# Score products of stacked halves: a step's fp32 product becomes one fp32r product per head, from the second batch on

## The chip, the cores and the metric

The kernel runs on one core of a Trainium2 chip. The metric is the time of one execution on the device, in microseconds (us). Before the change it is 457.97 us, the median of three runs (457.73 to 460.65).

## The reference, cut to what matters

```python
def _attn_ref(q, k, v, i_gate, f_gate, o_gate):      # 4 batches, 8 heads, 768 tokens, 40 wide
    for t in range(S):
        m_new = np.maximum(f_gate[:, :, t] + m, i_gate[:, :, t])
        f_stab = np.exp(f_gate[:, :, t] + m - m_new)
        i_stab = np.exp(i_gate[:, :, t] - m_new)
        C = f_stab[..., None, None] * C + i_stab[..., None, None] * np.einsum('bhd,bhe->bhde', vt, kt)
        n = f_stab[..., None] * n + i_stab[..., None] * kt
        h_tilde = np.einsum('bhde,bhe->bhd', C, qt)
        denom = np.maximum(np.abs(np.einsum('bhd,bhd->bh', n, qt)[:, :, None]), 1.0)
        y[:, :, t] = o * h_tilde / denom             # o is the sigmoid of o_gate

def _moe_ref(x, w_tok1, w_tok2, w_ch1, w_ch2):       # x: 4 x 768 x 320
    h = np.maximum(x.transpose(0, 2, 1) @ w_tok1, 0.0) @ w_tok2
    u = x + h.transpose(0, 2, 1)
    return u + np.maximum(u @ w_ch1, 0.0) @ w_ch2
```

## The kernel before

The attention is done in chunks of 128 tokens: six chunks for each batch `ba`, and in each chunk three **steps** of 3, 3 and 2 heads. Step `m` (0 to 17) of a batch is chunk `m // 3`, group `m % 3`. A step multiplies keys by queries into one PSUM bank (`step_scores`), DVE multiplies that with the decays (`scores`, L851), and the product with the values follows two steps later (`step_values`). Beside that, a state of 40 x 41 for each head is carried from chunk to chunk (`step_state` on PE, `state` on DVE).

The dense layers of a batch `b` are three stages: two token products with transposes between them (here the **head stage**), then 24 **slots**. In a slot PE runs `hidden(slot)` (8 products of 384 columns) and `project(slot - 1)` (9 products of 320 columns). Between the two stands one attention step of the next batch: for b = 0 step `slot - 3`, for b = 1 and 2 step `slot + 2`, steps 0 and 1 lying in the head stage. So attention of batch 1, 2 and 3 is spread over the slots of batch 0, 1 and 2, and the slots of batch 3 hold none. `attention` goes on to step number 23, since values, division and output of a chunk come later than its scores.

All fp32 data that must keep its precision is split. The dense layers hold a high and a low half in fp32r and add three products (high x high, high x low, low x high). The scores are an exception: they are plain fp32 products of one block of keys (`kd`, 3 heads x 40 rows on 120 partitions) with a block-diagonal arrangement of queries (`qz`, 384 columns), so a step needs one product. Each fp32 product stands in the trace as two records.

Each engine's order is written out by hand. In a slot, with step `m`:

- PE: `hidden(slot)`, `step_scores(m)`, `step_state(m - 1)`, `step_values(m - 2)`, `project(slot - 1)`. The last waits for the low half `h_lo` of the slot before (`h2_lo`).
- ACT: `h_hi` of the slot (L755), the exponentials of step m + 1 (L613), `p_high(m)` (L623, waits for DVE's `scores(m)`). Where m + 1 begins a chunk, the exponentials come behind `p_high(m)` and are followed by the query decays (L595) and the values' high half (L599), all in `chunk_start`. Then `v_middle` (L603) in the first step of a chunk, and `x_high` (L647).
- DVE: `h_lo` of the slot (L974), `scores(m)` (L851), `state(m - 1)` (L881, L890), `p_low(m - 1)` (L860), once a chunk `values` (L901 to L912).
- POOL: `rest(m)` (L489, L491, waits for `p_high(m)`), and for each chunk the decay mask (L499), the scaled queries (L507), the weighted values (L517), two pieces of the values' split (L551, L556) and `x_low` (L521).
- SP issues nearly all loads, in a fixed order with waits for free buffers: for each chunk keys and queries for the scores (L316, L319), decays `gb` (L328), values `kv` (L341), query decays `gq` (L353), queries `qd` (L357); ahead of chunk 2 of a batch the output gate `x` (L368).

## Time and profile before

| | before |
|---|---|
| median of three runs | 457.97 us |
| the profiled execution | 460.83 us, its span 459.1 us |
| PE busy | 440.7 us (96%) |
| DVE busy | 259.1 us (56%) |
| ACT busy | 209.4 us (46%) |
| POOL busy | 209.1 us (46%) |
| DMA | 47.38 MB, mean 103 GB/s |

The shares are means over stages with different loads: the slots that hold attention steps (about 80 to 155, 180 to 245 and 286 to 351 us) use all engines, the slots of batch 3 (from 390 us) use PE nearly alone. The time between two rows of one kind in the timeline (its first column is the start) says more than their durations, since consecutive instructions of an engine overlap by some 0.1 us.

### The profile page before, as it was taken

The page shows a single profiled execution, that of the slowest core. Times are in us where ns is not written, and L with a number is a line of the kernel's source. Part 1 is how long each engine was busy: PE and PEld are TensorE (multiplying, and loading weights), DVE is VectorE, ACT ScalarE, POOL GpSimd, SP SyncE. Part 2 cuts the span into 40 slices and gives each one's busy share as a digit, 9 for nine tenths or more (in the row PEclk, how much of TensorE's full clock was granted, in tenths as well). Part 3 has the DMA queues.
Part 4 walks back from the last instruction along what each step waited for, and adds up shares of the span by engine and source line. Part 5 has one row for each costly group of instructions (what it writes and reads, how often), then busy time and mean ns, then how long its engine had stood idle before and what let it go on. Part 6 is the DMA issues. An engine that isn't in the chain of part 4 may idle for free.

```text
span 459.1 us, 9511 instructions
## 1 busy us (share of the span) xinstructions
PE 440.7 (96%) x3463; PEld 407.9 (89%) x3463; DVE 259.1 (56%) x592; ACT 209.4 (46%) x517; POOL 209.1 (46%) x293
## 2 busy tenths in 40 slices
PE   7899989998999998999999998999999998999996
PEld 3587878998999997999999997899999997999996
DVE  8588965678865346776663236677674326222212
ACT  3665449665555247655552136755552213211120
POOL 7524410888886242988871204698883000000000
PEclk9899999999999999999999999999999999999999
DMA  7666991343344414544344013444410010000101
GB/s 215 191 172 192 348 256 39 104 115 129 95 134 136 140 44 115 148 127 131 127 152 141 1 44 87 144 135 140 126 60 1 1 43 1 0 2 0 45 1 43
DMA packets 36617, 47.38 MB, mean 103 GB/s; under 512 B 3357, under 2 KB 29083, under 8 KB 36571
## 3 DMA queue, kind: packets, MB, share of 16 engines
q1 hardware_dynamic: 35674, 45.76, 33.1%
q10 hardware_dynamic: 896, 1.02, 0.6%
q8 instruction: 28, 0.46, 0.4%
q14 instruction: 19, 0.15, 0.1%
HBM read 42.73 MB, written 4.03 MB: 102 GB/s over the span
## 4 chain that ended last, share of the span: by engine, by line
PE 83%; issue 6%; DVE 4%; ACT 3%; POOL 2%; DMA 1%; ACTq 0%; DVEq 0%; POOLq 0%
PE pC L1151 32%; PE pA L1222 7%; PE pA L1223 7%; PE pA L1224 7%; PE pS L1063 6%; PE pA L1151 5%; PE pY L1120 4%; PE pA L1226 3%; PE pA L1227 3%; PE pY L1099 2%; PE pN L1075 2%; DMA x<-o_gate_dram 1%; PE pA L1181 1%; POOL vw L517 1%; DVE pb L860 1%
## 5 line engine op out<-in xcount | busy, mean ns | idle before, releaser
L974 DVE SCALAR_TENSOR_TENSOR h_lo<-pA,h_hi 128x384 fp32r<-128x384 f32 x96 | 53.5, 557 | 148.0 <-ACT h_hi L755 147.9
L755 ACT ACTIVATE h_hi<-pA 128x384 fp32r<-128x384 f32 x96 | 46.9, 489 | 138.7 <-PE pA L1227 138.6
L1151 PE MATMUL pC<-wc_hi,h_hi 128*128 128x320 f32 x288 | 94.1, 327 | 0.8 <-DVE wc_lo L841 0.8
L1151 PE MATMUL pC<-wc_lo,h_hi 128*128 128x320 f32 x288 | 88.7, 308 | 0.0
L1151 PE MATMUL pC<-wc_hi,h_lo 128*128 128x320 f32 x288 | 88.5, 307 | 0.0
L489 POOL TENSOR_TENSOR gb<-gb,pb 128x384 f32<-128x384 f32 (+1 forms) x54 | 51.7, 957 | 65.7 <-ACT pb L623 65.4
L1222 PE MATMUL pA<-uT_hi,wc_hi 128*128 128x384 f32 x192 | 65.3, 340 | 1.9 <-DVE uT_hi L952 1.9
L1223 PE MATMUL pA<-uT_lo,wc_hi 128*128 128x384 f32 x192 | 64.7, 337 | 0.0
L1224 PE MATMUL pA<-uT_hi,wc_lo 128*128 128x384 f32 x192 | 64.3, 335 | 0.0
L1151 PEld LDWEIGHTS pC<-wc_hi,h_hi 128*128 128x128 f32 x288 | 54.0, 188 | 2.1 <-DVE h_lo L974 1.1
L1151 PEld LDWEIGHTS pC<-wc_lo,h_hi 128*128 128x128 f32 x288 | 54.2, 188 | 0.1
L1151 PEld LDWEIGHTS pC<-wc_hi,h_lo 128*128 128x128 f32 x288 | 54.0, 188 | 0.0
L613 ACT ACTIVATE gb<-gb,aT 128x128 f32<-128x128 f32 x144 | 47.6, 392 | 1.5 <-POOL gb L499 1.5
L1063 PE MATMUL pS<-qz,kd 120*128 120x384 f32 (+1 forms) x126 | 47.1, 454 | 0.0
L623 ACT ACTIVATE pb<-gb 128x384 bf16<-128x384 f32 (+1 forms) x54 | 26.4, 489 | 36.0 <-DVE gb L851 35.5
L860 DVE TENSOR_TENSOR pb<-gb,pb 128x384 bf16<-128x384 f32 (+1 forms) x54 | 38.6, 716 | 0.1
L1222 PEld LDWEIGHTS pA<-uT_hi,wc_hi 128*128 128x128 f32 x192 | 36.0, 187 | 3.0 <-DVE uT_hi L952 2.9
L521 POOL TENSOR_TENSOR x_lo<-x,x_hi 128x320 fp32r<-128x320 f32 x24 | 21.5, 896 | 33.4 <-ACT x_hi L647 33.4
L1224 PEld LDWEIGHTS pA<-uT_hi,wc_lo 128*128 128x128 f32 x192 | 36.0, 188 | 0.0
L1223 PEld LDWEIGHTS pA<-uT_lo,wc_hi 128*128 128x128 f32 x192 | 36.0, 188 | 0.0
L499 POOL TENSOR_SCALAR_AFFINE_SELECT gb<-gb 128x384 f32<-128x384 f32 (+1 forms) x54 | 29.8, 581 | 5.9 <-DMA gb<-g_dram 5.9
L851 DVE TENSOR_TENSOR gb<-pS,gb 128x384 f32<-128x384 f32 (+1 forms) x63 | 31.8, 504 | 1.1 <-PE pS L1063 0.8
(128 smaller groups left out, 885.0 us busy)
## 6 DMA issues: line engine op xcount, KB each, us to landing
gb<-g_dram SPq DMA_DIRECT2D x18, 512.0 KB, 4.0
kv<-kvN_dram SPq DMA_DIRECT2D x24, 324.0 KB, 4.1
kd<-kT_dram SPq DMA_DIRECT2D x24, 180.0 KB
qz<-qT_dram SPq DMA_DIRECT2D x72, 60.0 KB
out_dram<-u SPq DMA_DIRECT2D x24, 160.0 KB, 1.9
qd<-qT_dram SPq DMA_DIRECT2D x20, 180.0 KB, 2.6
gq<-g_dram SPq DMA_DIRECT2D x45, 60.0 KB
wc_raw<-w_ch_dram SPq DMA_DIRECT2D x6, 384.0 KB, 5.8
```

What stands on the lines that cost most here:

```text
L489: nc.gpsimd.tensor_tensor(tile, tile, pb[:, g, 0, 0:HEADS[g], :], ALU.subtract).then_inc(p_rest, 1)
L499: nc.gpsimd.affine_select(out=tile, in_=tile, compare_op=ALU.is_ge, fill=NEG, base=0, pattern=[[0, HEADS[g]], [1, L]], channel_multiplier= ...
L613: last = nc.scalar.activation(tile, tile, ACT.Exp, bias=aT[:, c, bass.ds(head, 1)])
L755: nc.scalar.activation(h2[0][:, slot % 2], pA[slot % 2][:, 0:HALF], ACT.Relu).then_inc(h2_hi, 1)
L851: nc.vector.tensor_tensor(tile, scores_bank(ba, m)[:, 0:n * L].rearrange("p (h t) -> p h t", h=n), tile, ALU.mult).then_inc(p_ready, 1)
L860: nc.vector.tensor_tensor(pb[:, g, 2, 0:n, :], gb[:, c % Q, GH * g:GH * g + n, :], pb[:, g, 1, 0:n, :], ALU.subtract).then_inc(p_split, 1)
L974: nc.vector.scalar_tensor_tensor(h2[1][:, slot % 2], pA[slot % 2][:, 0:HALF], 0.0, h2[0][:, slot % 2].bitcast(F32), ALU.max, ALU.subtract) ...
L1063: mm(scores_bank(ba, m)[:, 0:n * L], kd[0:n * D, r, g, :], qz[0:n * D, r, g, 0:n, :].rearrange("p h t -> p (h t)"), start=True, stop=True) ...
L1151: ins = mm(dst, a[p], b[q], start=first and n == 0, stop=last and n == 2)
L1222: mm(dst, wc1[0][:, t, f], uh[:, t, cols], start=t == 0, stop=False)
L1223: mm(dst, wc1[0][:, t, f], ul[:, t, cols], start=False, stop=False)
L1224: mm(dst, wc1[1][:, t, f], uh[:, t, cols], start=False, stop=False)
```

## The change

From batch 1 on, the scores of a head are one fp32r product of 128 columns over 120 rows, in which the three products of the halves are stacked: `kq` comes from the host with the key's and the query's 40 rows in the order 0:40, 0:24, 0:40, 24:40. ACT makes the high half of the whole tile (120 x 768, or x 512 for two heads) and DVE overwrites 40 rows of the keys and 40 other rows of the queries with their low half, two subtractions for a step. So rows 0 to 39 give key high x query low, rows 64 to 103 key low x query high, and the remaining 40 rows high x high. A step then has 3 (or 2) products in place of one.

The halves of step `k` are made ahead: in `attention(ba, m)` for step m + 2 (for m = 2 step m + 1, for m = 3 both), at the end of what DVE does for step m, and on ACT ahead of `x_high`. The last ones of a batch make the first three of the next. The first three of batch 1 are made by POOL, ahead of L551's counterpart in its first chunk. `kq_raw` and `kq_stack` have one buffer for each group.

On SP, `kd` and `qz` are loaded for batch 0 alone; then a chunk loads its decays, two steps of `kq` (360 KB each), the values, the third step, query decays and queries. The output gate of batch 1 is loaded ahead of chunk 1 of that batch (it was behind it). `gq` has two buffers in place of three from batch 1 on, and `qz`, `kd` and the gate's scratch tiles share their memory with `kq_raw`, `kq_stack`, `vb` and `pb`.

On PE, in a slot of batch 1 with a two-head step, before:

```order
L1227 MATMUL pA<-uT_hi,wc_lo 128x384
L1063 MATMUL pS<-qz,kd 128x256
L1075 MATMUL pN<-vw,kv 120x123
L1099 MATMUL pY<-st,qd 128x123
L1120 MATMUL pY<-vb,pb 128x41 x18
```

and now, with the three-head slot behind it:

```order
L1352 MATMUL pA<-uT_hi,wc_lo 128x384
L1186 MATMUL pS<-kq_stack 128x128 x2
L1198 MATMUL pN<-vw,kv 120x123
L1222 MATMUL pY<-st,qd 128x123
L1243 MATMUL pY<-vb,pb 128x41 x18
...
L1186 MATMUL pS<-kq_stack 128x128 x3
```

The place of the scores is the same; one fp32 product has become two or three fp32r products.

On ACT, in the slot whose step is the last of a chunk (two heads), before (L755 is `h_hi` of this slot and of the next):

```order
L755 ACTIVATE h_hi<-pA 128x384
L623 ACTIVATE pb<-gb 128x256
L613 ACTIVATE gb<-gb,aT 128x128 x3
L595 ACTIVATE gq<-gq 120x384
L599 ACTIVATE vb<-kv 128x328
L647 ACTIVATE x_hi<-x 128x320
L755 ACTIVATE h_hi<-pA 128x384
```

and now:

```order
L851 ACTIVATE h_hi<-pA 128x384
L709 ACTIVATE pb<-gb 128x256
L699 ACTIVATE gb<-gb,aT 128x128 x3
L679 ACTIVATE gq<-gq 120x384
L685 ACTIVATE vb<-kv 128x328
L735 ACTIVATE kq_stack<-kq_raw 120x768
L743 ACTIVATE x_hi<-x 128x320
L851 ACTIVATE h_hi<-pA 128x384
```

The high half of a later step (L735) stands behind the exponentials, the query decays and the values' high half of the next chunk.

On DVE, the slot with the middle step of a chunk and the beginning of the next one, before:

```order
L974 SCALAR_TENSOR_TENSOR h_lo<-pA,h_hi 128x384
L851 TENSOR_TENSOR gb<-pS,gb 128x384
L881 TENSOR_TENSOR stn<-pN,blocks 120x123
L890 SCALAR_TENSOR_TENSOR st<-st,gq,stn 120x123
L860 TENSOR_TENSOR pb<-gb,pb 128x384
L901 TENSOR_TENSOR x<-pY,x 128x320
L903 TENSOR_SCALAR den<-pY 128x8
L906 SCALAR_TENSOR_TENSOR den<-pY,den 128x8
L909 RECIPROCAL den<-den 128x8
L912 TENSOR_TENSOR x<-x,den 128x320
L974 SCALAR_TENSOR_TENSOR h_lo<-pA,h_hi 128x384
```

and now:

```order
L956 TENSOR_TENSOR pb<-gb,pb 128x384
L997 TENSOR_TENSOR x<-pY,x 128x320
L999 TENSOR_SCALAR den<-pY 128x8
L1002 SCALAR_TENSOR_TENSOR den<-pY,den 128x8
L1005 RECIPROCAL den<-den 128x8
L1008 TENSOR_TENSOR x<-x,den 128x320
L1030 TENSOR_TENSOR kq_stack<-kq_raw,kq_stack 40x384
L1032 TENSOR_TENSOR kq_stack<-kq_raw,kq_stack 40x384
L1083 SCALAR_TENSOR_TENSOR h_lo<-pA,h_hi 128x384
L947 TENSOR_TENSOR gb<-pS,gb 128x256
```

Two subtractions (L1030, L1032) now stand ahead of the `h_lo` of the next slot. There are 102 of them in the program, 2 for each of 51 steps.

The diff, cut to its core:

```diff
@@ program: constants and buffers
+FIRST_PREPARED = 3
+PREPARES_AT = 2
+TWO_AT = 3
+K_LOW, Q_LOW = slice(64, 64 + D), slice(0, D)
...
+        kq_raw = sb("kq_raw", [ROWS, NG, 2, GH, L])
+        kq_stack = sb("kq_stack", [ROWS, NG, 2, GH, L], F32R)
...
-        gq = sb("gq", [ROWS, Q, NG, L])
+        gq = sb("gq", [ROWS, R, NG, L])
...
+        def prepares(ba, m):
+            if m < PREPARES_AT:
+                return []
+            steps = [m + 1] if m < TWO_AT else [m + 1, m + 2] if m == TWO_AT else [m + 2]
+            n = STEPS + (FIRST_PREPARED if ba < B - 1 else 0)
+            return [later(ba, k) for k in steps if k < n and later(ba, k) >= FIRST_PREPARED]
@@ SP
+            def load_step(ba, m):
+                c, g = divmod(m, NG)
+                k = later(ba, m)
+                if k < NG:
+                    sp.wait_ge(s_mm, STEPS)
+                elif k < NG + FIRST_PREPARED:
+                    sp.wait_ge(kq_first, 2 * (k - NG + 1))
+                else:
+                    sp.wait_ge(kq_lo, 2 * (k - NG - FIRST_PREPARED + 1))
+                sp.dma_start(kq_raw[:, g], kq[ba - 1, c, :, g]).then_inc(kq_in[g], 16)
...
             def load_rest(ba, c):
-                if ba > 0:
-                    load_decays(ba, c)
                 load_values(ba, c)
+                load_step(ba, NG * c + 2)
                 if c > 0:
-                    load_inter(ba, c)
+                    load_query_decays(ba, c)
+                    load_queries(ba, c)
 
             def load_chunk(ba, c):
-                load_scores(ba, c)
+                load_two_steps(ba, c)
                 load_rest(ba, c)
...
-            for c in range(R):
-                load_chunk(1, c)
+            load_chunk(1, 0)
...
                     load_o(b + 1)
-                    for c in range(R, NC):
+                    for c in range(1 if b == 0 else R, NC):
                         load_chunk(b + 1, c)
@@ POOL, in the first chunk of batch 1
+            def prepare_first(m):
+                _, g = divmod(m, NG)
+                pool.wait_ge(kq_in[g], 16)
+                raw, stack = step_tiles(kq_raw, g), step_tiles(kq_stack, g)
+                nc.gpsimd.tensor_copy(kq_stack[:, g, :, 0:HEADS[g], :], kq_raw[:, g, :, 0:HEADS[g], :]).then_inc(kq_first_hi, 1)
...
@@ ACT, attention
                 if ba > 0 and m % NG == 0 and 0 <= m < STEPS:
                     v_middle(ba, m // NG)
+                for k in prepares(ba, m):
+                    step_high(k)
                 c = chunk_at(ba, m, 1)
...
+            def step_high(k):
+                g = k % NG
+                act.wait_ge(kq_in[g], 16 * (k // NG + 1))
+                act.wait_ge(s_mm, STEPS + k - NG + 1)
+                nc.scalar.activation(kq_stack[:, g, :, 0:HEADS[g], :], kq_raw[:, g, :, 0:HEADS[g], :],
+                                     ACT.Copy).then_inc(kq_hi, 1)
@@ DVE, attention
                 if c is not None and (ba > 0 or c > 0):
                     values(ba, c)
+                if ba > 0:
+                    for k in prepares(ba, m):
+                        step_low(k)
+
+            def step_low(k):
+                raw, stack = step_tiles(kq_raw, k % NG), step_tiles(kq_stack, k % NG)
+                dve.wait_ge(kq_hi, k - FIRST_PREPARED + 1)
+                nc.vector.tensor_tensor(stack[0][K_LOW], raw[0][K_LOW], stack[0][K_LOW].bitcast(F32),
+                                        ALU.subtract).then_inc(kq_lo, 1)
+                nc.vector.tensor_tensor(stack[1][Q_LOW], raw[1][Q_LOW], stack[1][Q_LOW].bitcast(F32),
+                                        ALU.subtract).then_inc(kq_lo, 1)
@@ PE, from batch 1 on (batch 0 keeps the product of before, as first_scores)
             def step_scores(ba, m):
-                c, g = divmod(m, NG)
-                k = STEPS * ba + m
-                n, r = HEADS[g], c % R
-                if g == 0:
-                    pe.wait_ge(qk_in[r], 16 * QK_DMAS * (ba * (NC // R) + c // R + 1))
-                held = 2 if ba == 0 else 1
-                if k >= held:
-                    pe.wait_ge(p_ready, k - held + 1)
-                mm(scores_bank(ba, m)[:, 0:n * L], kd[0:n * D, r, g, :],
-                   qz[0:n * D, r, g, 0:n, :].rearrange("p h t -> p (h t)"),
-                   start=True, stop=True).then_inc(s_mm, 1)
+                g = m % NG
+                k = later(ba, m)
+                if k < FIRST_PREPARED:
+                    pe.wait_ge(kq_first, 2 * (k + 1))
+                else:
+                    pe.wait_ge(kq_lo, 2 * (k - FIRST_PREPARED + 1))
+                pe.wait_ge(p_ready, STEPS + k)
+                for j in range(HEADS[g]):
+                    last = mm(scores_bank(ba, m)[:, j * L:(j + 1) * L], kq_stack[:, g, 0, j, :], kq_stack[:, g, 1, j, :],
+                              start=True, stop=True)
+                last.then_inc(s_mm, 1)
```

## Rows read from the trace of the kernel before

**Rows 1.** The page: busy us, share of the span, instructions of each engine.

```profile
PE 440.7 (96%) x3463; PEld 407.9 (89%) x3463; DVE 259.1 (56%) x592; ACT 209.4 (46%) x517; POOL 209.1 (46%) x293
```

**Rows 2.** Table of stretches: a steady one, with attention in every slot.

```profile
core 0: us, PE busy (x) PEld busy (x) DVE busy (x) ACT busy (x) POOL busy (x), PEclk, DMA share, GB/s
200.00:240.00 40.00, 40.00 (x377) 38.02 (x376) 28.37 (x71) 21.30 (x56) 32.67 (x44) 1.00 0.40 129
```

**Rows 3.** Timeline of PE, one chunk: start us, us, engine, line, tiles.

```profile
215.75 0.59 PE L1063 MATMUL pS<-qz,kd 80*128 80x256 f32 x2
216.19 0.37 PE L1075 MATMUL pN<-vw,kv 128*120 128x123 f32 x2
...
219.87 0.81 PE L1063 MATMUL pS<-qz,kd 120*128 120x384 f32 x2
220.51 0.30 PE L1075 MATMUL pN<-vw,kv 128*80 128x82 f32 x2
...
228.31 0.38 PE L1063 MATMUL pS<-qz,kd 80*128 80x256 f32 x1
```

**Rows 4.** Timeline of PE in batch 0: short fp32 products with 128 weight columns.

```profile
45.22 0.77 PE L1110 MATMUL pY<-kv,gb 128*128 128x41 f32 x6
45.82 0.89 PE L1063 MATMUL pC<-qz,kd 120*128 120x384 f32 x2
```

**Rows 5.** Timeline of PE in batch 1's slots: fp32r products of 384 columns.

```profile
222.77 0.34 PE L1222 MATMUL pA<-uT_hi,wc_hi 128*128 128x384 f32 x1
222.94 0.34 PE L1223 MATMUL pA<-uT_lo,wc_hi 128*128 128x384 f32 x1
```

**Rows 6.** Timeline of DVE, the same chunk.

```profile
216.47 0.56 DVE L974 SCALAR_TENSOR_TENSOR h_lo<-pA,h_hi 128x384 fp32r<-128x384 f32 x1 [0.27 <-ACT h_hi L755]
216.95 0.41 DVE L851 TENSOR_TENSOR gb<-pS,gb 128x256 f32<-128x256 f32 x1
...
217.96 1.04 DVE L860 TENSOR_TENSOR pb<-gb,pb 128x384 bf16<-128x384 f32 x1
220.59 0.56 DVE L974 SCALAR_TENSOR_TENSOR h_lo<-pA,h_hi 128x384 fp32r<-128x384 f32 x1 [1.59 <-ACT h_hi L755]
221.06 0.55 DVE L851 TENSOR_TENSOR gb<-pS,gb 128x384 f32<-128x384 f32 x1
...
222.39 0.41 DVE L860 TENSOR_TENSOR pb<-gb,pb 128x256 bf16<-128x256 f32 x1
224.88 0.56 DVE L974 SCALAR_TENSOR_TENSOR h_lo<-pA,h_hi 128x384 fp32r<-128x384 f32 x1 [2.08 <-ACT h_hi L755]
225.36 0.55 DVE L851 TENSOR_TENSOR gb<-pS,gb 128x384 f32<-128x384 f32 x1
...
228.00 0.75 DVE L912 TENSOR_TENSOR x<-x,den 128x320 f32<-128x320 f32 x1
```

**Rows 7.** Timeline of ACT, the same chunk.

```profile
217.40 0.42 ACT L623 ACTIVATE pb<-gb 128x256 bf16<-128x256 f32 x1 [0.96 <-DVE gb L851]
...
219.38 0.46 ACT L647 ACTIVATE x_hi<-x 128x320 fp32r<-128x320 f32 x1
222.40 0.48 ACT L603 ACTIVATE vb<-kv 128x328 bf16<-128x328 f32 x1 [0.23 <-POOL kv L551]
```

**Rows 8.** Durations of single lines: ns min/median/max, first and last start.

```profile
L588 ACT ACTIVATE wt_hi<-wt_raw x4: 830/848/852, 32.8 to 46.8; 128x768 fp32r<-128x768 f32 x4
L860 DVE TENSOR_TENSOR pb<-gb,pb x54: 408/552/1284, 83.4 to 352.3; 128x384 bf16<-128x384 f32 x36, 128x256 bf16<-128x256 f32 x18
```

**Rows 9.** Groups of the page: L860, with its mean ns.

```profile
L860 DVE TENSOR_TENSOR pb<-gb,pb 128x384 bf16<-128x384 f32 (+1 forms) x54 | 38.6, 716 | 0.1
```

**Rows 10.** Timeline of POOL, the same chunk.

```profile
217.90 0.68 POOL L489 TENSOR_TENSOR gb<-gb,pb 128x256 f32<-128x256 f32 x1 [0.48 <-ACT pb L623]
...
222.32 1.25 POOL L489 TENSOR_TENSOR gb<-gb,pb 128x384 f32<-128x384 f32 x1
```

**Rows 11.** Waits: who waited for whom, us in total, times, longest.

```profile
POOL gb L489 <- ACT pb L623: 65.4, 35, 10.3
```

More of the change, by code:

```diff
@@ L107, in program, with first @@
         wt1, wt2, wc1, wc2 = [[hi, lo] for hi, lo in zip(highs, lows)]
+        with ExitStack() as early:
+            def first(name, shape, dt=F32):
+                return early.enter_context(nc.sbuf_tensor(name, shape, dt))
+            qz = first("qz", [ROWS, R, NG, GH, L])
+            sums_row = first("sums_row", [NH, 2 * S])
+            carry_all = first("carry", [NH, S])
+            kd = first("kd", [ROWS, R, NG, L])
+            gp = first("gp", [3 * NH, S], BF16)
+            g_mid = first("g_mid", [NH, S], BF16)
+            eye = first("eye", [128, 128], BF16)
+            above = first("above", [128, L], BF16)
+            pick = first("pick", [3 * NH, NH], BF16)
+            pick_q = first("pick_q", [3 * NH, NG * GH, D], BF16)
+            gq_first = first("gq_first", [ROWS, NG, L])
+        kq_raw = sb("kq_raw", [ROWS, NG, 2, GH, L])
+        kq_stack = sb("kq_stack", [ROWS, NG, 2, GH, L], F32R)
+        vb = sb("vb", [128, 2, 3, H, E1], BF16)
+        pb = sb("pb", [128, NG, 3, GH, L], BF16)
         qd = sb("qd", [ROWS, R, NG, L])
[L110 to L111 removed]
         kv = sb("kv", [128, R, KV])
         vw = sb("vw", [128, 2, H, E1])
[L115 to L117 removed]
         gb = sb("gb", [128, Q, H, L])
[L119 to L120 removed]
+        gq = sb("gq", [ROWS, R, NG, L])
         st = sb("st", [ROWS, 2, NG, GH, E1])
@@ L163, in program, with gq_at, step_tiles @@
         pN = bank("pN")
+        def gq_at(ba, c):
+            if ba == 0:
+                return gq_first[:, :, :] if c % Q == R else gq[:, c % Q]
+            return gq[:, c % R]
+        def step_tiles(tensor, g):
+            return [tensor[:, g, side, 0:HEADS[g], :] for side in range(2)]
         def scores_bank(ba, m):
@@ L179, in program @@
         gb_in = [sem(f"gb_in{i}") for i in range(Q)]
-        gq_in = [sem(f"gq_in{i}") for i in range(Q)]
+        gq_in = [sem(f"gq_in{i}") for i in range(R)]
+        kq_in = [sem(f"kq_in{i}") for i in range(NG)]
+        kq_hi = sem("kq_hi")
+        kq_lo = sem("kq_lo")
+        kq_first_hi = sem("kq_first_hi")
+        kq_first = sem("kq_first")
         g_out = sem("g_out")
@@ L548, in attention @@
                         pool.wait_ge(v_weighed, (NC - 1) * ba + c + 1)
+                    if n == NC:
+                        for m in range(FIRST_PREPARED):
+                            prepare_first(m)
                     pool.wait_ge(v_hi, n - NC + 1)
@@ L1125, in attention @@
             def attention(ba, m):
-                if m < STEPS:
+                if m < STEPS and ba > 0:
                     step_scores(ba, m)
                 if ba == 0:
+                    if m < STEPS:
+                        first_scores(m)
                     if m in (1, 4):
@@ L1265, in rows, with stacked @@
         return np.ascontiguousarray(padded.reshape(B, NG, ROWS, NC, L).transpose(0, 3, 2, 1, 4))
+    def stacked(a):
+        order = np.r_[0:D, 0:64 - D, 0:D, 64 - D:D]
+        heads = np.concatenate([a[1:], np.zeros((B - 1, NG * GH - H, S, D), np.float32)], axis=1)
+        return heads.reshape(B - 1, NG, GH, NC, L, D).transpose(0, 3, 5, 1, 2, 4)[:, :, order]
     def by_partition(w, k):
```

105 lines of the change are left out of this document (60 added, 45 removed).

## The prediction

> **What bounds the kernel now.** I read the page's shares first, then the table of stretches, then one chunk's timeline on every engine. PE is busy 96% of the span, the others about half [rows 1]. A mean over stages hides what matters, so look at the stretch from 200 to 240 us, where every slot holds an attention step [rows 2]: PE 40.0 of 40 us, DVE 28.4 (71%), POOL 32.7 (82%), ACT 21.3 (53%), at a granted clock of 1.00. PE bounds it, but two engines are near. The chunk from 215.75 to 228.31 us takes 12.56 us for three slots [rows 3]. Over it DVE is idle for 1.59, 2.08 and 0.27 us, 3.94 in all, each time until ACT's `h_hi` comes [rows 6]. So DVE is used for 8.6 us of the 12.56. The reader should see two things: what PE can save, and that whatever is given to DVE has 3.9 us at most to hide in, less what PE saves.
>
> **PE's scores.** The product of a three-head step takes from 219.87 to 220.51, 0.64 us, that of a two-head step from 215.75 to 216.19, 0.44 us [rows 3]. No row shows an fp32r product of 128 columns. From below: fp32r products of 384 columns follow each other at 0.17 us [rows 5], so 128 columns would be 0.06 us if only columns counted. From above: the fp32 price, half of the 256-column step, 0.22 us for 128 columns. Between them stand six records with 41 columns and a full load of 128 weight columns, 0.60 us from 45.22 to 45.82, 0.10 us each [rows 4]; there the load sets the pace, and the new products load as much. I take 0.10. A three-head step then costs 0.30 (saves 0.34), a two-head step 0.20 (saves 0.24); a chunk saves 0.92 us, and 18 chunks 16.6 us, if PE stays the bound. A chunk would take 11.64 us.
>
> TensorE's page in the Trainium skill (TensorE: Matmul & The Clock Gate, Back-to-back issue gap) gives about 81 ns for each 128-column product in a stream of loads and products; by it the 16.6 us would be 19. Nothing below needs that.
>
> **DVE's subtractions.** Two for each of 51 steps, over 384 or 256 columns, both inputs in SBUF. L860 is of the same kind and widths: 0.55 us for 384 columns, 0.41 for 256 when nothing disturbs it [rows 8]. Instructions that follow each other overlap by about 0.08 us (the `h_lo` of 0.56 us starts 0.47 us ahead of the next instruction [rows 6]). So a pair is 0.47 + 0.55 = 1.02 us, for two heads 0.74. A chunk gets 2.8 us more. Alone that fits: 8.6 + 2.8 = 11.4, just under PE's 11.64. I do not think that it fits in practice, for two reasons.
>
> **First, the order.** A pair stands ahead of the next slot's `h_lo`, and waits for ACT's high half of the same step, which itself comes behind `p_high` and so behind DVE's scores of this slot. That closes a loop in each slot, from the end of `scores` to the end of the next. Laid out with the rows of the same chunk:
>
> - Two-head slot. Scores end at 216.95 + 0.41 = 217.36 [rows 6]. ACT then runs `p_high`, three exponentials, query decays and the values' high half, until `x_hi` starts at 219.38 [rows 7]. The new copy goes in front of that one; 768 columns are 0.84 us (L588 at 0.83 to 0.85 [rows 8]), so it ends at 220.22. The pair ends at 221.27; `h_lo` and scores of 384 columns (0.47 + 0.55) end at 222.29: 4.93 us.
> - First step of a chunk. Scores end at 221.61. ACT's `v_middle` ends at 222.80 less overlap [rows 7], the copy of 512 columns (two thirds of 0.84) at 223.36, the pair of 0.74 at 224.13, `h_lo` and scores at 225.15: 3.54 us.
> - Middle step. Scores end at 225.91, DVE's own work with the division ends at 228.75 [rows 6], the pair at 229.7, `h_lo` and scores of 256 columns (0.47 + 0.41) at 230.6: 4.7 us.
>
> Sum 13.2 us for a chunk, with the old blocking but none of the new, already over 12.56.
>
> **Second, POOL.** L860 has a mean of 716 ns [rows 9] against 0.50 undisturbed (two of 0.55 and one of 0.41). In the chunk it shows why: the L860 of 217.96 takes 1.04 us, having started 0.06 after POOL's L489 of 0.68 us [rows 10]; 0.49 too long. The one of 222.39 takes its 0.41, and it is POOL's L489 of 222.32 that is stretched, to 1.25 us. One of the two waits for the other. Six new subtractions a chunk, each delayed like an L860 on average (0.21 us), are 1.3 us. So I take **14.4 us for a chunk**, 0.6 us more than now for each slot.
>
> **Where that holds.** Steps 2 to 15 of each of three batches carry a full load: 42 slots by 0.6 are 25 us. In steps 16 and later of a batch PE and DVE both have less to do, and I cost the pairs there at nothing, covered by idle DVE. Steps 0 and 1 carry no pair and save PE 0.34 each: 2 us off in three batches. In batch 0 four of the slots also split weights on ACT and DVE, and there the pair adds its whole 1.0 us in place of 0.6: 1.8 us on. The sum is +25 us.
>
> **Other edits.** POOL's first three steps (a copy and two subtractions each) fall in its longest wait, 10.3 us ahead of its first `rest` of batch 1 [rows 11]; nothing, or a few tenths where they block DVE's weight pieces. The loads of a chunk grow from 360 to 1080 KB. Over 14.4 us that is 50 GB/s on top of 129, a DMA share of 0.40 becoming about 0.56 [rows 2], and a tile is asked for at least a slot ahead: nothing. Waits that SP gets for two `gq` buffers end when a chunk's state is added, two slots before the decays are read: nothing. The output gate is loaded sooner by what no longer stands ahead of it: at most some tenths of a us.
>
> The profiled execution takes 460.8 us, 2.9 above the median of 458.0. 460.8 + 25 = 486 for it, and **483 us** against the median.
>
> **The rivals.**
>
> 1. *The subtractions fit into DVE's gaps* and PE stays the bound: 11.64 us a chunk, 458 - 16.6 = 441 us. For it: the sum 11.4 above. Against it: the loop of the two-head slot (4.93 us where 3.9 are to be had), and that 82% of POOL's time is taken. It would need loop and blocking both to vanish. 8%.
> 2. *Loop without blocking.* 13.2 us a chunk or a little less, with gaps in POOL's work (it gets more of them as slots grow) letting the pairs through: 0.0 to 0.2 us a slot, less the 2 us of steps 0 and 1. 456 to 465 us; 17%, of which 10% within 1% of now.
> 3. *DVE and POOL alternate.* The two subtractions of a pair follow each other, so that a POOL instruction that waits for the first gets in ahead of the second. With four of six held up for a whole POOL instruction (32.67 us over 44 [rows 2], 0.74 us) the blocking is 3.0 us in place of 1.3, a chunk 16.1, a slot +1.2: 42 by 1.2 less 0.3, about +50, 505 us. It decides once POOL has work pending at both moments. 17%. The Trainium skill states this as a rule (SBUF — State Buffer, SBUF: two separate sides): whichever of a GpSimd instruction and a VectorE instruction with two SBUF inputs starts first holds the shared ports to its end. Both cases of L860 above agree with it.
> 4. *Loads come late.* One buffer a group means that a tile's load waits for the subtraction of three steps before. If each slot waited 1 us for it, +42 and 500 us. Against it: SP had whole slots of slack for the same loads. 3%.
> 5. *The product costs what fp32 costs* (0.22 us a head). PE then saves nothing, and DVE still bounds: 485 us, inside the forecast's range.
>
> The forecast itself (DVE the bound with partial blocking, 465 to 500 us) has 55%. About 1% is what this kernel's runs can tell from no change, 453.4 to 462.6 us. Faster: 8%. Within: 10%. Slower: 82%. The range leaves out rival 1 and the lower part of 2, and reaches to rival 3: 459 to 505 us.
>
> **What would show it.** Right: in the slots of batches 0 to 2 PE waits for `h_lo` of DVE at the first product of `project`, where it never did; slots of 4.6 to 4.9 us, the longest the one of the two-head step; DVE busy over 85% in the stretch with attention; the two subtractions with a mean near 0.7 us, and POOL's counterpart of L489 longer than before in the mean. The slots of batch 3 unchanged. Wrong in size of the PE term: score products spaced at other than 0.10 us. Wrong as a whole: DVE still idle ahead of `h_lo` in every slot and slots of 3.9 us. PE's own clock plays no part as long as the granted 1.00 stays; it is the first thing to look at if all engines seem slower.

## The result: 506 us where 483 were forecast

| | before | after |
|---|---|---|
| median (runs) | 459.31 us (457.73 to 461.18, 4) | 505.77 us (505.15 to 506.49, 4) |
| ratio, 95% interval | | 1.1015 (1.0982 to 1.1048) |
| span of the profiled execution | 459.1 us | 503.3 us |
| mean granted clock | 0.996 | 0.962 |

The changed kernel is 10% slower, 0.8 us outside the upper end of the range. The page after, to be read beside [rows 1]:

```profile
PE 447.1 (89%) x3499; PEld 419.4 (83%) x3499; DVE 322.1 (64%) x694; ACT 240.4 (48%) x568; POOL 232.8 (46%) x302
```

The table of stretches after, to be read beside [rows 2]:

```profile
core 0: us, PE busy (x) PEld busy (x) DVE busy (x) ACT busy (x) POOL busy (x), PEclk, DMA share, GB/s
200.00:240.00 40.00, 36.09 (x324) 35.20 (x324) 34.00 (x72) 20.39 (x51) 28.03 (x36) 0.93 0.64 168
```

DVE went from 28.4 to 34.0 of 40 us, 85%, and PE from all of it to 36.1. PE now waits, and the waits after (engine, tile and line, who was waited for; us in total, times, longest) say where:

```profile
DVE h_lo L1083 <- ACT h_hi L851: 95.0, 53, 2.6
ACT pb L709 <- DVE gb L947: 83.7, 49, 4.3
DVE kq_stack L1030 <- ACT kq_stack L735: 34.6, 32, 2.6
PE pY L1222 <- DVE x L997: 12.6, 9, 1.9
PE pC L1276 <- DVE u L1096: 9.7, 3, 3.6
PE pS L1186 <- DVE kq_stack L1032: 9.7, 3, 3.6
PE pS L1186 <- DVE gb L947: 4.8, 9, 0.6
```

The four rows of PE are its largest waits, 36.8 us in all, none at the place that the forecast named (the first product of `project`, for `h_lo`). They fall at the first product into the next chunk's value bank (L1222, state by queries, which waits for DVE to have read the chunk before, L997), at the scores, and three times behind the final adds (L1096). The third row is the new wait of DVE for ACT's copy.

Where the time lies, by the distance from one `h_hi` to a later one in batch 2 (slot 0 is the first of the 24; the last row is from the head stage's first `h_hi` to slot 0 and from slot 18 to slot 23; 5.4 us between batches, the same in both, are left out):

| us | before | after | difference | forecast |
|---|---|---|---|---|
| slots 0 to 3 | 15.64 | 22.29 | +6.65 | +2.4 |
| slots 4 to 12, three chunks | 37.39 | 44.71 | +7.3 | +5.4 |
| slots 13 to 17 | 18.90 | 21.38 | +2.5 | +0.6 |
| head stage, slots 18 and on | 29.14 | 29.08 | -0.1 | -0.7 |

Batches 0 to 3 differ by +13.1, +17.4, +16.4 and +0.3 us; work starts 2.9 us earlier (of that below), together the 44.2 us between the spans. The forecast had 9.5, 7.7, 7.7 and 0.

The start of batch 2 after, first ACT, then DVE and PE:

```profile
314.05 1.28 ACT L659 ACT_TABLE_LOAD   x1
315.34 1.80 ACT L659 ACTIVATE x<-x 128x1920 f32<-128x1920 f32 x1
317.36 0.83 ACT L735 ACTIVATE kq_stack<-kq_raw 120x768 fp32r<-120x768 f32 x1
318.21 0.56 DVE L1030 TENSOR_TENSOR kq_stack<-kq_raw,kq_stack 40x384 fp32r<-40x384 f32 x1 [2.61 <-ACT kq_stack L735]
319.49 0.90 PE L1186 MATMUL pS<-kq_stack 120*128 120x128 f32 x3 [3.63 <-DVE kq_stack L1032]
```

In slot 0 ACT computes the sigmoid of the batch's output gate (L659), with its table load 3.1 us, as it did before the change. The copy for step 3 now stands behind it. Step 3's halves are made a single step ahead, in this slot, so PE's scores of step 3 wait 3.63 us for them. Batch 1 has the same (2.91 us). In batch 0 PE waits 3.12 us at step 3 too; there the copy stands behind the next chunk's exponentials, decays and values on ACT.

One steady chunk of batch 2 on DVE after, to be read beside [rows 6]:

```profile
337.69 0.54 DVE L947 TENSOR_TENSOR gb<-pS,gb 128x384 f32<-128x384 f32 x1
...
339.85 0.43 DVE L1030 TENSOR_TENSOR kq_stack<-kq_raw,kq_stack 40x256 fp32r<-40x256 f32 x1 [0.63 <-ACT kq_stack L735]
340.31 0.61 DVE L1032 TENSOR_TENSOR kq_stack<-kq_raw,kq_stack 40x256 fp32r<-40x256 f32 x1
340.85 0.54 DVE L1083 SCALAR_TENSOR_TENSOR h_lo<-pA,h_hi 128x384 fp32r<-128x384 f32 x1
341.31 0.54 DVE L947 TENSOR_TENSOR gb<-pS,gb 128x384 f32<-128x384 f32 x1
...
342.64 1.26 DVE L956 TENSOR_TENSOR pb<-gb,pb 128x384 bf16<-128x384 f32 x1
343.83 0.48 DVE L997 TENSOR_TENSOR x<-pY,x 128x320 f32<-128x320 f32 x1
...
347.21 0.41 DVE L947 TENSOR_TENSOR gb<-pS,gb 128x256 f32<-128x256 f32 x1
...
350.49 0.56 DVE L1030 TENSOR_TENSOR kq_stack<-kq_raw,kq_stack 40x384 fp32r<-40x384 f32 x1 [1.25 <-ACT kq_stack L735]
351.08 1.12 DVE L1032 TENSOR_TENSOR kq_stack<-kq_raw,kq_stack 40x384 fp32r<-40x384 f32 x1
352.13 0.54 DVE L1083 SCALAR_TENSOR_TENSOR h_lo<-pA,h_hi 128x384 fp32r<-128x384 f32 x1
352.60 0.54 DVE L947 TENSOR_TENSOR gb<-pS,gb 128x384 f32<-128x384 f32 x1
```

From the end of one `scores` (L947) to the next: 338.23 to 341.85, 3.62 us; to 347.62, 5.77; to 353.14, 5.52. Sum 14.91, as all three chunks of the table show (14.90, 14.91, 14.90). POOL beside it, as in [rows 10]:

```profile
342.54 0.95 POOL L556 TENSOR_TENSOR gb<-gb,pb 128x384 f32<-128x384 f32 x1
...
350.90 0.89 POOL L602 TENSOR_TENSOR x_lo<-x,x_hi 128x320 fp32r<-128x320 f32 x1 [1.40 <-ACT x_hi L743]
```

The L956 of 342.64 started 0.10 after POOL's L556; that ends at 343.49, and L956 0.41 later. The L1032 of 351.08 started 0.18 after POOL's L602; that ends at 351.79, and L1032 0.41 later. Two subtractions of one form in one pair take 0.56 and 1.12 us. The Trainium skill's rule (SBUF — State Buffer, SBUF: two separate sides), by which the first of the two engines to start holds the shared ports to its end, agrees with both.

PE in the same chunk after, beside [rows 3]:

```profile
342.40 0.34 PE L1186 MATMUL pS<-kq_stack 120*128 120x128 f32 x2
342.57 0.42 PE L1198 MATMUL pN<-vw,kv 128*120 128x123 f32 x2
344.68 0.46 PE L1222 MATMUL pY<-st,qd 120*128 120x123 f32 x2 [1.69 <-DVE x L997]
...
345.68 0.47 PE L1276 MATMUL pC<-wc_lo,h_hi 128*128 128x320 f32 x1
345.95 0.47 PE L1276 MATMUL pC<-wc_hi,h_lo 128*128 128x320 f32 x1
...
349.77 0.45 PE L1186 MATMUL pS<-kq_stack 120*128 120x128 f32 x3
350.06 0.32 PE L1198 MATMUL pN<-vw,kv 128*80 128x82 f32 x2
...
351.30 0.31 PE L1276 MATMUL pC<-wc_hi,h_lo 128*128 128x320 f32 x1
351.45 0.31 PE L1276 MATMUL pC<-wc_hi,h_hi 128*128 128x320 f32 x1
```

Two score products take 0.17 us, three 0.29: 0.09 to 0.10 each, near the 0.10 taken from [rows 4]. `project`'s products stand 0.27 apart at 345.68 and 0.15 apart at 351.30; in the first stretch the clock was at its lower level.

### The profile page after: what moved, and what is told of

Read it like the earlier page. It is cut to its first block, busy times and chain, and to the rows that moved or that the text cites. A ratio compares the mean times of both kernels' runs of the same rounds, so it can differ in the third digit from the quotient of the medians.

```text
span 503.3 us, 9818 instructions
## 1 busy us (share of the span) xinstructions
PE 447.1 (89%) x3499; PEld 419.4 (83%) x3499; DVE 322.1 (64%) x694; ACT 240.4 (48%) x568; POOL 232.8 (46%) x302
## 4 chain that ended last, share of the span: by engine, by line
PE 53%; DVE 18%; issue 10%; ACT 10%; POOL 6%; DMA 2%; SPq 1%; ACTq 0%; DVEq 0%; POOLq 0%
PE pC L1276 21%; PE pA L1347 4%; PE pA L1276 4%; PE pA L1348 4%; PE pA L1349 4%; DVE kq_stack L1030 3%; DVE pb L956 2%; DVE kq_stack L1032 2%; DVE gb L947 2%; ACT kq_stack L735 2%; DVE h_lo L1083 2%; PE pA L1352 2%; PE pY L1243 2%; PE pA L1351 2%; POOL vw L598 2%
## 5 line engine op out<-in xcount | busy, mean ns | idle before, releaser
L1276 PE MATMUL pC<-wc_hi,h_hi 128*128 128x320 f32 x288 | 97.7, 339 | 10.5 <-DVE u L1096 9.7
L1276 PE MATMUL pC<-wc_hi,h_lo 128*128 128x320 f32 x288 | 92.8, 322 | 0.0
L1276 PE MATMUL pC<-wc_lo,h_hi 128*128 128x320 f32 x288 | 92.7, 322 | 0.0
L556 POOL TENSOR_TENSOR gb<-gb,pb 128x384 f32<-128x384 f32 (+1 forms) x54 | 49.7, 921 | 88.4 <-ACT pb L709 87.6
L1347 PE MATMUL pA<-uT_hi,wc_hi 128*128 128x384 f32 x192 | 68.4, 356 | 2.4 <-DVE uT_hi L1061 2.3
L1276 PEld LDWEIGHTS pC<-wc_hi,h_hi 128*128 128x128 f32 x288 | 56.8, 197 | 11.9 <-issue 11.4
L1276 PEld LDWEIGHTS pC<-wc_hi,h_lo 128*128 128x128 f32 x288 | 57.3, 199 | 0.0
L1276 PEld LDWEIGHTS pC<-wc_lo,h_hi 128*128 128x128 f32 x288 | 57.2, 199 | 0.0
L1030 DVE TENSOR_TENSOR kq_stack<-kq_raw,kq_stack 40x384 fp32r<-40x384 f32 (+1 forms) x51 | 30.8, 604 | 35.2 <-ACT kq_stack L735 34.6
L602 POOL TENSOR_TENSOR x_lo<-x,x_hi 128x320 fp32r<-128x320 f32 x24 | 22.4, 934 | 38.0 <-ACT x_hi L743 38.0
L1032 DVE TENSOR_TENSOR kq_stack<-kq_raw,kq_stack 40x384 fp32r<-40x384 f32 (+1 forms) x51 | 38.9, 762 | 1.6
L1186 PEld LDWEIGHTS pS<-kq_stack 120*128 120x128 f32 x144 | 23.5, 197 | 18.6 <-DVE kq_stack L1032 10.9
L735 ACT ACTIVATE kq_stack<-kq_raw 120x768 fp32r<-120x768 f32 (+1 forms) x51 | 38.4, 757 | 0.0
L956 DVE TENSOR_TENSOR pb<-gb,pb 128x384 bf16<-128x384 f32 (+1 forms) x54 | 38.3, 709 | 0.1
```

The source lines that it names most:

```text
L556: nc.gpsimd.tensor_tensor(tile, tile, pb[:, g, 0, 0:HEADS[g], :], ALU.subtract).then_inc(p_rest, 1)
L735: nc.scalar.activation(kq_stack[:, g, :, 0:HEADS[g], :], kq_raw[:, g, :, 0:HEADS[g], :], ACT.Copy).then_inc(kq_hi, 1)
L956: nc.vector.tensor_tensor(pb[:, g, 2, 0:n, :], gb[:, c % Q, GH * g:GH * g + n, :], pb[:, g, 1, 0:n, :], ALU.subtract).then_inc(p_split, 1)
L1030: nc.vector.tensor_tensor(stack[0][K_LOW], raw[0][K_LOW], stack[0][K_LOW].bitcast(F32), ALU.subtract).then_inc(kq_lo, 1)
L1032: nc.vector.tensor_tensor(stack[1][Q_LOW], raw[1][Q_LOW], stack[1][Q_LOW].bitcast(F32), ALU.subtract).then_inc(kq_lo, 1)
L1276: ins = mm(dst, a[p], b[q], start=first and n == 0, stop=last and n == 2)
```

## The experiments

Fifteen kernels. All ratios are to the kernel before, with a 95% interval. What a kernel leaves out or narrows, its expectation says.

### The change without the subtractions, and with narrow ones

```diff
 # without: ACT's copy signals PE itself
-                                     ACT.Copy).then_inc(kq_hi, 1)
+                                     ACT.Copy).then_inc(kq_lo, 2)
...
 # narrow: both subtractions (K_LOW, Q_LOW) over 32 columns
-                nc.vector.tensor_tensor(stack[0][K_LOW], raw[0][K_LOW], stack[0][K_LOW].bitcast(F32),
+                nc.vector.tensor_tensor(stack[0][K_LOW][:, 0:1, 0:32], raw[0][K_LOW][:, 0:1, 0:32], stack[0][K_LOW][:, 0:1, 0:32].bitcast(F32),
```

> The changed kernel without DVE's two subtractions per step (the low halves are left out, the high half stands in their rows); ACT signals in their place. Loads, copies on ACT and the fp32r products stay. If DVE's pairs make the loss: slots of 3.9 us, no wait of PE for DVE, 440 to 447 us. If the larger loads or ACT's copies make it: above 470 us. If the fp32r products gained nothing on PE: about 458 us.

> The changed kernel with both subtractions kept in their place and with their waits, but 32 columns wide in place of 384 or 256 (most of the low halves is left out). It takes the width away and leaves the order: DVE still waits for ACT's copy ahead of the next h_lo. If the order alone costs: the two-head step's slot stays near 4.5 us and the time is 450 to 465 us. If only the width and the blocking cost: the same as without the subtractions, 440 to 447 us.

Without them 469.53 us, 1.0229 (1.0196 to 1.0261); narrow ones 482.79, 1.0512 (1.0479 to 1.0545). So the width of the subtractions, with what POOL adds to it, is worth 506 - 483 = 23 us. That they stand there, each waiting for ACT, is worth 13, though a narrow one has a median under 0.2 us:

```profile
L1030 DVE TENSOR_TENSOR kq_stack<-kq_raw,kq_stack 40x32 fp32r<-40x32 f32 x51 | 14.5, 285 | 37.6 <-ACT kq_stack L735 37.0
```

(51 of them, mean 285 ns, and 37.0 us of idle DVE ahead of them for ACT's copy.) And even without any subtraction the kernel is 10 us slower than before, where the products should have saved. Against the next kernel, which narrows the copies too (460.27 us), 9 us of it are the width of ACT's copies.

### The products alone, then with POOL's blocking taken down too

```diff
+                n = HEADS[g] if k < 2 * NG else 1
+                cols = L if k < 2 * NG else 1
-                nc.scalar.activation(kq_stack[:, g, :, 0:HEADS[g], :], kq_raw[:, g, :, 0:HEADS[g], :],
-                                     ACT.Copy).then_inc(kq_hi, 1)
+                nc.scalar.activation(kq_stack[:, g, :, 0:n, 0:cols], kq_raw[:, g, :, 0:n, 0:cols],
+                                     ACT.Copy).then_inc(kq_lo, 2)
...
 # second kernel, in addition; POOL's other two-input operations (L588, L635, L640) likewise
-                nc.gpsimd.tensor_tensor(tile, tile, pb[:, g, 0, 0:HEADS[g], :], ALU.subtract).then_inc(p_rest, 1)
+                nc.gpsimd.tensor_tensor(tile[:, 0:1, 0:32], tile[:, 0:1, 0:32], pb[:, g, 0, 0:1, 0:32], ALU.subtract).then_inc(p_rest, 1)
```

> The changed kernel without subtractions, and with ACT's copies one column wide once each buffer holds something (the scores of later steps come from stale halves). What stays are the fp32r products, their waits and the loads. If the products save what was forecast (0.92 us a chunk) and the loads are hidden: slots near 3.9 us and 440 to 447 us. If the loads or SP's order cost by themselves: 455 us or more, with waits on DMA or on SP. If the work of POOL, ACT and DVE around a chunk cannot go faster than 12.56 us anyway: 455 to 460 us, with PE waiting for DVE's x.

> The kernel with the fp32r products alone (no subtractions, copies one column wide once each buffer is filled), and with four of POOL's two-input instructions a chunk-step narrowed to 32 or 41 columns (the remainder of the decayed scores, the scaled queries, two pieces of the values' split; their results are left out). If POOL's hold on DVE's two-input instructions is what kept the products alone at 460 us: DVE's L958 back at 0.55 us, no wait of PE for x, slots of 3.9 us, 440 to 447 us. If the chain through DVE's scores and ACT binds without it: 452 us or more.

Products alone: 460.27 us, 1.0033 (1.0006 to 1.0061). With nothing given to DVE and next to nothing to ACT the saving is not there. Of the three chunks in slots 4 to 12 of batch 2 the first went from 12.32 to 11.59 us, but the others only from 12.48 and 12.59 to 12.42. PE now waits for the first copies, and a wait for the values that was 1.9 us in the whole program has grown:

```profile
PE pS L1184 <- ACT kq_stack L737: 4.9, 3, 1.7
PE pY L1220 <- DVE x L999: 4.8, 7, 1.9
```

In the chunk at 320 us PE's first value product waits for DVE's values (L999), which stand behind a `p_low` (L958) of 1.27 us, which started 0.11 after POOL's `rest` (L556):

```profile
318.88 0.91 DVE L988 SCALAR_TENSOR_TENSOR st<-st,gq,stn 120x123 f32<-120x123 f32 x1
319.71 1.27 DVE L958 TENSOR_TENSOR pb<-gb,pb 128x384 bf16<-128x384 f32 x1
320.90 0.48 DVE L999 TENSOR_TENSOR x<-pY,x 128x320 f32<-128x320 f32 x1
```

```profile
319.60 0.97 POOL L556 TENSOR_TENSOR gb<-gb,pb 128x384 f32<-128x384 f32 x1
```

With POOL's two-input operations narrowed as well (which shortens POOL's own work too, not only its blocking) the wait for the values is gone, `p_low` takes at most 0.70 us, the chunk of batch 2 takes 11.70 us (forecast for a PE that bounds: 11.64) and the kernel 451.11 us, 0.9815 (0.978 to 0.9849). The same narrowing of POOL in the kernel before is the control:

> The kernel before with the same narrowing of POOL's instructions, as a control. PE bounds it, so POOL's work is hidden: 456 to 460 us by every theory. A larger gain would mean that PE already waited for POOL or DVE there.

457.4 us, 0.9946 (0.9923 to 0.997). So the products save 6.3 us once POOL is out of the way, not 16.6. Against the control the 0.87 us of a chunk are there in batch 2 (12.57 to 11.70), while slots 0 to 3 grow from 14.70 to 17.07 us, with PE waiting for the first copies (the L1184 row above, 4.9 us in the second kernel too). And in two chunks of three the kernel before stood within 0.1 to 0.2 us of a second bound, the chain POOL `rest`, DVE `p_low`, DVE values, PE.

### The subtractions alone, on the kernel before

```diff
+            for rows in (slice(64, 104), slice(0, 40)):
+                one = ident[rows, :].unsqueeze(1).broadcast_to([D, n, L])
+                nc.vector.tensor_tensor(spare[rows, 0:n, :], one, one, ALU.subtract).then_inc(spare_done, 1)
```

> The kernel before with two subtractions more per step on DVE, of the same shapes, rows and places as the change's (both inputs in SBUF, results unused), and nothing else: no copies on ACT, no new waits between engines, the fp32 scores kept. If DVE's width and the blocking by POOL are the main cost: 475 us or more. If they fit into DVE's 3.9 us of idle time a chunk and the chain over ACT is what costs: 459 to 465 us.

484.52 us, 1.0546 (1.0513 to 1.0578): +25 us. A chunk takes 14.00 us, though these pairs wait for nobody.

```profile
L940 DVE TENSOR_TENSOR spare<-ident 40x384 f32<-40x384 f32 (+1 forms) x102 | 74.6, 731 | 3.2
```

731 ns is the mean; 3.2 us the idle time ahead of all 102. DVE's time, with what POOL adds, is enough for 1.5 of the 2.4 us that a chunk loses. The rest, from 14.00 to 14.90, comes with the copy and its place on ACT. At the two ends of the attention the difference is larger: here slots 0 to 3 take 18.73 us (+3.1, in the change +6.65) and slots 13 to 17 take 19.44 (+0.5, in the change +2.5).

### POOL narrowed in the changed kernel

> The changed kernel with the same narrowing of POOL's instructions. If blocking between POOL and DVE is the larger part of the loss: 465 to 480 us. If DVE's width and ACT's order set the pace without it (13.2 us a chunk by the forecast's layout, less the old blocking): 480 to 495 us.

495.44 us, 1.0751 (1.0693 to 1.0809); chunk 13.70. That is 10 us less, or 8 with the control's 2 taken off. The chunk's 1.2 us are near the 1.3 that the forecast gave to blocking. The narrowed instructions also end sooner, so this is the most that blocking can be worth here.

### Where the copy stands on ACT, and the values on DVE

```diff
             def attention(ba, m):
 
+                if ba > 0:
+                    for k in prepares(ba, m):
+                        step_high(k)
...
-                for k in prepares(ba, m):
-                    step_high(k)
...
 # second kernel, on DVE, in addition: p_low moved behind the values
-                if ba > 0 and (0 if ba == 1 else 1) < m <= STEPS:
-                    p_low(ba, m - 1)
                 c = chunk_at(ba, m, 0)
                 if c is not None and (ba > 0 or c > 0):
                     values(ba, c)
+                if ba > 0 and (0 if ba == 1 else 1) < m <= STEPS:
+                    p_low(ba, m - 1)
```

> The changed kernel with ACT's copy at the head of what it does for a step, ahead of the exponentials and of the copy that waits for DVE's scores. If ACT's order makes a good part of the loss (the copy delays the next h_hi by 0.8 us in each slot, and DVE's pair waits for it): the waits of DVE for the copy (34.6 us) go and 15 to 25 us come back, 481 to 491 us. If DVE's width and POOL's blocking alone set the pace: within 5 us of 505.

> The changed kernel with ACT's copy first, and on DVE a chunk's division and output (values) ahead of p_low, which waits for POOL. PE waits for that output before it may write the next chunk's bank (11.9 us in all with the copy first). If this wait is part of what sets the pace: most of it goes, 470 to 480 us. If DVE's sum of work binds: within 4 us of 486.

Copy first: 486.45 us, 1.0594 (1.0545 to 1.0642), 19 us less than the change with the same work. DVE's waits for the copy fell from 34.6 us to

```profile
DVE kq_stack L1031 <- ACT kq_stack L736: 4.6, 2, 2.3
```

and the chunk is 14.00 us, just that of the dummy pairs. With the values ahead of `p_low` it is 487.6, 1.0613 (1.0578 to 1.0647), no gain: PE's wait for the values falls from 11.9 to 3.1 us, and PE waits for `p_low` in its place.

```profile
PE pY L1244 <- DVE pb L957: 12.6, 15, 1.4
```

### Less lead: the pair a slot later, the halves one step ahead

```diff
 # first: from step 6 on, the pair of a step is made in the slot behind its copy's
-                    for k in prepares(ba, m):
+                    for k in prepares(ba, m) if m <= TWO_AT else prepares(ba, m - 1) if m > TWO_AT + 1 else []:
                         step_low(k)
...
 # second
-TWO_AT = 3
+TWO_AT = 99
```

> The changed kernel with the subtractions of a step one slot behind ACT's copy (from step 6 of a batch on), so DVE never waits for ACT there. If the wait for the copy is a part of the loss: DVE's idle time ahead of the first subtraction (34.6 us in all) goes and 10 to 20 us come back, 485 to 495 us. If width and blocking alone set the pace: within 5 us of 505.

> The changed kernel with every step prepared one step ahead, never two in one slot (in the change step 3 of each batch prepares two). If the double preparation makes the slot of 8 us at the start of each batch: about 4 us come back for each of three batches, 493 to 499 us. If that slot is long for another reason, or the shorter lead makes PE wait for each pair: 505 us or more, up to 520.

532.23 us, 1.1598 (1.1547 to 1.1648), and 566.75 us, 1.2363 (1.2329 to 1.2396). The first takes DVE's wait for ACT down to 10.8 us and yet loses 26 us, since PE then waits 54.0 us for the pair at the scores. In the second:

```profile
PE pS L1186 <- DVE kq_stack L1032: 88.5, 30, 5.3
DVE kq_stack L1030 <- ACT kq_stack L735: 75.0, 32, 5.3
ACT gq L679 <- DMA gq<-g_dram: 38.2, 12, 3.9
```

and its load queue waits too:

```profile
SPq L369 <- DVE kq_stack L1032: 258.0, 48, 13.5
```

The load of a step's tile waits for the pair of three steps before, and the query decays (L679) stand behind that load in SP's fixed order. A late pair thus delays a load that has nothing to do with it, and ACT with it.

### The order of the loads alone

```diff
 # kernel before, with the change's order: two steps' tiles, values, third step; output gate ahead of chunk 1
-            for c in range(R):
-                load_chunk(1, c)
+            load_chunk(1, 0)
...
-                    for c in range(R, NC):
+                    for c in range(1 if b == 0 else R, NC):
```

> The kernel before with the change's order of loads alone: each chunk's decays ahead of its keys and queries, the output gate of batch 1 ahead of the second chunk. Every theory expects the same here, 457 to 461 us, since POOL waits for decays only 5.9 us and once; a gain over 1% would mean that this part of the change is worth having by itself.

459.24 us, 0.9992 (0.9976 to 1.0009): nothing, as forecast. Its batches take the 106.5 us of before. Its first `h_hi` comes at 54.8 us, in the kernel before at 57.4. But kernels with the changed kernel's beginning started at 54.6 us (after), 55.7 (the doubled slot spread, below), 56.6 (narrow subtractions) and 57.1 (values first), and the dummy pairs' kernel, with the loads of before, at 55.3. So the 2.9 us look like scatter of the start, not like an effect of the change.

### The two places that the sum had left out

```diff
 # first: never two pairs in a slot
-PREPARES_AT = 2
+PREPARES_AT = 1
-TWO_AT = 3
+TWO_AT = 0
...
 # second: in slot 12 the three final adds (L1096) ahead of the pair
-                if ba > 0:
+                if ba > 0 and not (final_adds_after(ba, m)):
...
+                    if slot == NJ and more:
+                        for k in prepares(b + 1, step_in(b, NJ)):
+                            step_low(k)
```

> The changed kernel, but the halves of a step are always made two steps ahead (step 3's with step 1, step 4's with step 2), so that no slot holds two pairs of subtractions and two copies; output unchanged. Theory (the doubled step is most of what slots 0 to 3 of a batch lose): PE's three long waits of about 3.2 us at the score product of step 5 vanish, slots 0 to 3 of batch 2 take about 19.5 us instead of 22.3, and the time is near 497 us. Rival (DVE's and ACT's work is only moved to steps 1 and 2, and the late copies go on pushing each slot): slots 0 to 3 stay over 21.5 us and the time is 503 to 507 us.

> The changed kernel, but in slot 12 of each batch DVE's three final adds stand ahead of the pair of subtractions instead of behind it; output unchanged. Theory (the adds wait only because the pair ahead of them waits for ACT's copy): PE's wait of 3.6 us for the final adds falls to about 1 us, but the pair and the next low half come later by what the adds take, so that only DVE's idle time of 1.2 us is won for each of three batches: about 502 us. Rival (PE's wait is lost time in full): 2.6 us for each batch, about 498 us. A third: nothing changes, 505 us.

> The copy first in ACT's step (486 us by itself), the halves always two steps ahead, and the final adds ahead of the pair, together; output unchanged. If these are three separate losses, 486 less about 9 and 3 us, 474 us: still slower than the kernel before, since the pairs' own time and POOL's blocking remain. If they are one loss seen three times (DVE waits for the late copy), it stays at 483 to 487 us. A time under 458 us would mean that order was all there was to it.

*Two pairs in one slot:* 506.65 us, 1.1026 (1.0957 to 1.1094). Slots 0 to 3 fell to 19.52 us, as the theory had it, and PE's waits of over 3 us at L1186 are gone. But the head stage grew from 15.45 to 18.82, where step 1's copy and pair now stand ahead of the transposed halves:

```profile
311.82 0.43 PE L1306 MATMUL pA<-ident,u 128*128 128x128 f32 x2 [2.45 <-DVE uT_hi L1061]
```

The theory had the slots right and the rival the time. One long wait went (its expectation puts it at step 5; the rows show it at step 3), but a copy moved into the head stage, where PE waits 2.45 us for what stands behind it. Head stage and slots 0 to 3 together take 38.3 us in place of 37.7. That the doubled slot by itself sets the pace is not borne out.

*Final adds first:* 498.57 us, 1.0852 (1.0775 to 1.0928), 7 us less than the change. After, at the end of batch 2's attention, DVE and then PE:

```profile
380.30 0.56 DVE L1030 TENSOR_TENSOR kq_stack<-kq_raw,kq_stack 40x384 fp32r<-40x384 f32 x1 [1.24 <-ACT kq_stack L735]
380.88 1.10 DVE L1032 TENSOR_TENSOR kq_stack<-kq_raw,kq_stack 40x384 fp32r<-40x384 f32 x1
381.91 1.27 DVE L1096 TENSOR_TENSOR u<-pC,u 128x320 f32<-128x320 f32 x3
```

```profile
383.33 0.60 PE L1276 MATMUL pC<-wc_hi,h_hi 128*128 128x320 f32 x1 [3.59 <-DVE u L1096]
```

In the experiment the adds stand at

```profile
373.88 1.27 DVE L1099 TENSOR_TENSOR u<-pC,u 128x320 f32<-128x320 f32 x3
375.20 0.56 DVE L1033 TENSOR_TENSOR kq_stack<-kq_raw,kq_stack 40x384 fp32r<-40x384 f32 x1
```

PE's wait is gone, and slots 13 to 17 take 17.73 us in place of 21.38. This is the rival's case (498 us), not the theory's, which had counted only DVE's 1.2 idle us. PE's 3.6 us were lost in full, probably because DVE has less and less to do from here on and catches up. Batches 1 and 2 are 5.1 and 4.3 us shorter.

*All three orders:* 486.08 us, 1.0573 (1.0512 to 1.0635), the time of the copy first alone (whose slots 13 to 17 take 18.95 us already). The late copy and the late adds were one loss. Spreading gives nothing here either.

No version with the full output beats the kernel before.

## Why the forecast had the direction and missed the size

- **What bounds it: right.** DVE at 85% in the stretch (82% in the one from 320 us) where over 85% was foretold, with ACT's copy and POOL in its loop. The steady chunk was forecast at 14.4 us and took 14.9. The loops came out at 3.62 us (forecast 3.54), 5.77 (4.7) and 5.52 (4.93). The middle one was sized without blocking: its L956 took 1.26 us, and between scores and the end of the division lie 3.71 us instead of 2.84. The sign "slots of 4.6 to 4.9 us, the longest the one of the two-head step" failed: the forecast's own loops went from 3.54 to 4.93, and the longest was the middle one.
- **POOL's blocking, 1.3 us a chunk: right in size** (13.70 against 14.90 with POOL narrowed), partly by luck. It was to be six subtractions late by 0.21 us each. In the chunk shown it is one subtraction late by 0.56 us and one L956 by 0.71. The loops without it were then 0.4 us too short. One sign failed: POOL's `rest` was to have a longer mean, and the mean went from 957 to 921 ns. What stretched is the second subtraction (762 ns in the mean against 604 for the first). Rival 3, 3.0 us of blocking and 16.1 us a chunk, is given as 505 us; its own sum, 458 + 50, is 508. It came near the measured time, but not by its mechanism: no chunk of the three in the table took 16.1.
- **The two cases of L860, "both agree" with the rule on the shared ports: only one does by its recorded starts.** In [rows 10] POOL's `rest` of 222.32 starts 0.07 ahead of the L860 of 222.39 and is yet the one that is stretched. At such distances the recorded start does not tell who came first.
- **The step that failed: "42 slots by 0.6 are 25 us" together with "steps 16 and later ... at nothing".** A price read in the steady chunk was laid on slots that do other work. In slots 0 to 3 it is 6.65 us instead of 2.4, at the end 2.5 instead of 0.6. In batches 1 and 2 these two places miss 6.2 us each of the 9.7 and 8.7 missed there; the three chunks miss about 2, the head stage 0.6 to 1.4. The 3.6 missed in batch 0, where PE has the same two waits (3.12 and 2.50 us), were not broken down.
  - At the end the cover was named, idle DVE, but three final adds stand behind the pair and PE waits 3.6 us for them. This is shown by moving the adds. The pairs' own width costs there what the forecast gave (+0.5 with the dummy pairs).
  - At the start PE waits 3.63 us for step 3's pair, whose copy stands behind the sigmoid of the gate on ACT. In the sum neither appears. Then come the two pairs in one slot, which it does not name either: from 322.68 they take 3.5 us, to 326.21. In the same slot PE runs without a gap, 6.26 us to the next scores and most of it at the lower clock (the slot behind takes 3.65); DVE's next `h_lo`, behind the pairs, is idle only 0.3 us for the `h_hi` that waits for PE. So taking away one of the two alone would have gained little. This account is read from the rows; no run moved the sigmoid or the copy of step 3 alone. The copy first leaves the wait as it was (3.60), since the sigmoid still stands ahead of it.
- **PE's 0.10 us a product: right; "18 chunks 16.6 us, if PE stays the bound": wrong, even with the condition granted.** Products alone gained nothing (460.3), with POOL narrowed 6.3 us against its control. I had read PE as busy without a gap in [rows 2] and taken that for room behind it. The chain through POOL's `rest`, DVE's `p_low` and the values was 0.1 to 0.2 us behind in two chunks of three. Rival 1's 441 us was thus out of reach, whatever the subtractions did.
- **The loads and the gate at nothing: right** (459.2). The share of the DMA engines in the stretch is 0.64 (forecast 0.56).
- **"PE waits for `h_lo` at the first product of `project`": wrong place.** PE waits for what stands behind or ahead of the pair on DVE (the adds, the values), or for the pair itself.
- **Batch 3 unchanged: right** (82.1 and 82.4 us).
- **The clock.** The forecast left it out as long as 1.00 was granted. It was not always. How much of the 22 us is due to it is open. In the chunk shown it costs nothing that the rows show: where PE was at the lower level (345.6 to 349.0) DVE's `scores` of 347.21 came directly behind its `h_lo` and did not wait for PE. Behind the wait for the final adds it does cost: from 383.33 PE takes 4.27 us for `project` and `hidden`, in the next slot (from 388.43) 2.80, and DVE's next `h_lo` is idle 1.58 us for `h_hi`, which waits for PE.

## What to carry to other kernels

Before work is taken off an engine that is busy all the time, look how far behind the next chain is; here it was 0.1 to 0.2 us in 12.5 for two chunks of three, and the saving was worth nothing. A price from a steady chunk holds for steady chunks: go through the first and last slots of a stage by themselves, and look behind each added instruction for a short one that the bounding engine waits for, and ahead of it for long work done once a stage, such as the sigmoid here. Put what another engine waits for as early in its queue as it can go: moving ACT's copy to the front was worth 19 of the 46 us. Making the pair itself later is no cure once its consumer is near: a slot later cost 26 us.
